# Attention, a rational feed-forward and a soft mixture of experts: expert weights held in thirteen places and moved in pairs, and the last matmuls in another order

**Trace summary.** One profiled execution on the slowest core, in us unless ns is written; L12 is line 12 of the kernel. 1 busy time (PEld: TensorE's weight loads), 2 busy tenths in 40 slices (PEclk: granted clock), 3 DMA queues, 4 the chain that ended last, 5 costly groups with the idle time before them and its releaser, 6 DMA issues.

```text
span 522.9 us, 15793 instructions
## 1 busy us (share of the span) xinstructions
PE 505.4 (97%) x6568; PEld 380.8 (73%) x6568; DVE 439.8 (84%) x821; ACT 399.3 (76%) x776; POOL 0.2 (0%) x4
## 2 busy tenths in 40 slices
PE   7899999999999999999999999999999999999984
PEld 7667777877787787778777777877787787643442
DVE  5898999999999999999999999999999999751132
ACT  1878989888988988898888889888988988821122
POOL 0000000000000000000000000000000000000000
PEclk9999999999999999999999999999999999999998
DMA  8982275345113221312221231322113125999998
GB/s 338 419 347 102 84 263 199 119 172 182 43 62 104 60 85 62 104 43 72 92 81 65 61 105 44 96 68 79 68 61 103 47 79 207 414 408 410 409 404 363
DMA packets 23398, 85.29 MB, mean 163 GB/s; under 512 B 2592, under 2 KB 2720, under 8 KB 21408
## 3 DMA queue, kind: packets, MB, share of 16 engines
q1 hardware_dynamic: 23184, 84.09, 43.9%
q10 hardware_dynamic: 144, 0.20, 0.1%
HBM read 77.99 MB, written 6.29 MB: 161 GB/s over the span
## 4 chain that ended last, share of the span: by engine, by line
PE 90%; DMA 4%; ACT 2%; DVE 1%; SPq 1%; issue 1%; DVEq 0%; ACTq 0%
PE hb L407 18%; PE hb L409 17%; PE hb L408 17%; PE gb L337 9%; PE sl L454 4%; PE at L337 4%; PE mb L431 4%; PE at L384 3%; PE at L360 3%; DMA place<-w 2%; DMA g<-w_in 2%; PE at L597 1%; PE hb L597 1%; PE mb L439 1%; PE hb L343 1%; SPq L256 1%
## 5 line engine op out<-in xcount | busy, mean ns | idle before, releaser
L407 PE MATMUL hb<-w_hi,x_hi 128*128 128x512 f32 x384 | 162.8, 424 | 1.6 <-DVE x_lo L924 1.6
L409 PE MATMUL hb<-w_hi,x_lo 128*128 128x512 f32 x384 | 152.0, 396 | 0.0
L408 PE MATMUL hb<-w_lo,x_hi 128*128 128x512 f32 x384 | 151.5, 394 | 0.0
L716 ACT ACTIVATE hs<-hb 128x512 f32<-128x512 f32 x96 | 57.1, 595 | 48.3 <-PE hb L409 47.0
L409 PEld LDWEIGHTS hb<-w_hi,x_lo 128*128 128x128 f32 x384 | 72.3, 188 | 17.7
L407 PEld LDWEIGHTS hb<-w_hi,x_hi 128*128 128x128 f32 x384 | 72.3, 188 | 15.9 <-issue 2.0
L408 PEld LDWEIGHTS hb<-w_lo,x_hi 128*128 128x128 f32 x384 | 72.6, 189 | 11.8
L933 DVE SCALAR_TENSOR_TENSOR h<-h,few,ab 128x512 f32<-128x512 f32 x96 | 71.8, 748 | 10.6 <-ACT h L720 10.4
L938 DVE SCALAR_TENSOR_TENSOR tt<-tt,cst,hs 128x512 f32<-128x512 f32 x96 | 72.2, 752 | 3.4
L725 ACT ACTIVATE h<-h,few 128x512 f32<-128x512 f32 x96 | 70.2, 731 | 5.8 <-DVE h L933 4.4
L948 DVE SCALAR_TENSOR_TENSOR g<-tt,cst,h 128x512 f32<-128x512 f32 x96 | 71.5, 746 | 2.3 <-ACT h L729 0.2
(11 more groups left out here) (150 smaller groups left out, 539.8 us busy)
## 6 DMA issues: line engine op xcount, KB each, us to landing
place<-w SPq DMA_DIRECT2D x60, 512.0 KB, 9.3
v_in<-v_windows SPq DMA_DIRECT2D x24, 520.0 KB, 3.6
kw<-k_windows SPq DMA_DIRECT2D x24, 512.0 KB, 4.4
qT<-q_t SPq DMA_DIRECT2D x24, 256.0 KB, 2.8
wout<-w_out_t SPq DMA_DIRECT2D x4, 1024.0 KB, 15.2
wout<-w_out SPq DMA_DIRECT2D x4, 1024.0 KB, 7.8
g<-w_in SPq DMA_DIRECT2D x3, 1024.0 KB, 10.7
out_dram<-o_c SPq DMA_DIRECT2D x6, 512.0 KB, 4.6
```

The costliest lines, as they stand in the source:

```text
L407: mm(o, x_hi[:, p, xs], w_hi[:, f, kd, :], start=kd == 0, stop=False)
L408: mm(o, x_hi[:, p, xs], w_lo[:, f, kd, :], start=False, stop=False)
L409: i = mm(o, x_lo[:, p, xs], w_hi[:, f, kd, :], start=False, stop=kd == KD - 1)
```

**Old kernel.**

- median of 3 runs: 524.55 us (524.44 to 525.28)
- profiled execution, its own time: 524.7 us
- its span, first to last instruction: 522.9 us
- TensorE busy: 505.4 us, 97%
- VectorE, ScalarE busy: 439.8 us, 399.3 us
- bytes moved: 85.29 MB
- granted TensorE clock, mean: 0.997 of full speed

**Computes.**

```python
# attention, per chunk c of 32 rows
scores = scale * np.matmul(q_c, k_full.transpose(0, 1, 3, 2))
a = np.exp(scores - np.max(scores, axis=-1, keepdims=True))
out[:, :, c_start:c_end] = np.matmul(a / (np.sum(a, axis=-1, keepdims=True) + 1e-09), v_full)
# feed-forward, w_in (512, 2048), w_out (2048, 512)
h = x @ w_in
x = (P(h) / (Q(h) + 1e-6)) @ w_out
# mixture: phi (512, 32), w1 (8, 512, 1024), w2 (8, 1024, 512)
logits = x @ phi
d = softmax over tokens of logits; c = softmax over slots of logits
slot_input = d.T @ x
slot_out[e] = np.maximum(slot_input[e] @ w1[e], 0.0) @ w2[e]
return c @ slot_out
```

**Modification.**

1. The dynamic DMA scratch is made smaller (1024 instead of the default), and `early` grows from 9216 to 13312 elements a partition, so from 9 pieces to 13. `part` and `dT` give up their own tiles and share the columns of `cst` that held `phi`, which is not read after the start. For that `part_copy` waits for `dk_psum` too, the last transpose of `dT`.
2. The weights lie in DRAM as pairs of experts, and a pair of pieces is moved by one transfer of 1 MB with rows of 8 KB (`load_pair`). There are 22 pairs, 44 places, so 11 whole stages; two of the pairs lie in two places and are loaded by two transfers. A stage beyond the eleventh waits once for `stage_used`. The last stage is loaded in four transfers with 4 KB rows, where before there were eight with rows of 2 KB.
3. TensorE's tail has another order: stage 8 ahead of the second transposes, `slot_rows(0)` in the middle of stage 13, and the first `combine` in three groups of four outputs, between the stages 13, 14 and 15. The second `combine` has seven PSUM banks instead of five.

```diff
-        early = sb("early", [P, 9216])
+        early = sb("early", [P, 13312])
-        part = sb("part", [P, P])
-        dT = sb("dT", [P, P])
+        part = dT = cst[:, 2 * P:2 * P + KD * NS]
...
-        EARLY, ATT, WF, LATE, LEFT_G, TMP = 9, 3, 16, 2, 2, 3
+        EARLY, ATT, WF, LATE, LEFT_G, TMP = 13, 3, 16, 2, 2, 3
+        pairs = [in_early + QB * i for i in range(0, EARLY - 1, 2)]
+        pairs += [(in_early + QB * (EARLY - 1), in_att), in_att + QB]
+        for f in range(0, FC):
+            pairs += [in_hi + QB * 2 * f, in_lo + QB * 2 * f]
+        pairs += [in_att + QB * ATT, in_g, in_tmp, in_wout, in_wout + 2 * QB, (in_tmp + 2 * QB, in_wout + 7 * QB)]
+        RING = 2 * len(pairs)
+        STAGES = RING // 4
...
-        o_bank = [at[:, 0, :], at[:, 1, :], gb[:, :], at[:, 2, :], sl[:, :]]
+        o_bank = [at[:, 0, :], at[:, 1, :], gb[:, :], at[:, 2, :], sl[:, :], hb[:, 0, :], hb[:, 1, :]]
+        o_banks = (5, 7)
...
+            def load_pair(stage, x, part=None):
                 i = stage - 8
+                src = w1[2 * (stage // 4) + x, stage % 4] if i < 0 else w2[i // 4, 2 * (i // 2 % 2) + x, i % 2]
+                at_once = ring[2 * (stage % STAGES) + x]
+                if part is None and at_once:
+                    sp.dma_start(at_once[:, :], src).then_inc(stage_ready[stage], 16)
+                    return
+                for half in (range(2) if part is None else (part,)):
+                    sp.dma_start(place(stage, 2 * x + half), src[:, QUARTER * half:QUARTER * half + QUARTER]
+                                 ).then_inc(last_ready if part else stage_ready[stage], 16)
...
             expert_hidden(1, 3)
+            expert_out(8)
             expert_turns(1)
-            for stage in range(8, 13):
+            for stage in range(9, 13):
                 expert_out(stage)
+            expert_out(13, (0, 1))
             slot_rows(0)
-            expert_out(13)
-            combine(0)
+            expert_out(13, (2, 3))
+            combine(0, 0)
             expert_out(14)
-            expert_out(15)
+            combine(0, 1)
+            expert_out(15, (0, 1))
+            combine(0, 2)
+            expert_out(15, (2, 3))
             slot_rows(1)
-            combine(1)
+            for a in range(PAIRS // 4):
+                combine(1, a)
...
                 need(act, lT_psum, n)
+                need(act, dk_psum, n)
                 A(part[:, :], l_bank(n)[:, 0:P], ACT.Copy).then_inc(part_sb, 1)
...
-    nc = _bacc.Bacc("TRN2", target_bir_lowering=False, num_devices=1)
+    nc = _bacc.Bacc("TRN2", target_bir_lowering=False, num_devices=1, dynamic_dma_scratch_size=1024)
```

More of the change, by code:

```diff
@@ L22, in build @@
     FT = F // P
-    E, _, _, FE = w1.shape
+    E, FE = 2 * w1.shape[0], w1.shape[3] // 2
     NS = 4 * E
@@ L103, in build, with place, landings @@
             "w_hi", "w_lo", "qT", "hs", "early", "g", "wout"))
-        EARLY, ATT, WF, LATE, LEFT_G, TMP = 9, 3, 16, 2, 2, 3
+        EARLY, ATT, WF, LATE, LEFT_G, TMP = 13, 3, 16, 2, 2, 3
         assert offset["x_hi"] >= in_att + ATT * QB and offset["hs"] >= in_att + (ATT + LATE) * QB
         assert offset["early"] >= in_tmp + TMP * QB and offset["wout"] >= in_early + EARLY * QB
[L107 to L119, removed]
+        pairs = [in_early + QB * i for i in range(0, EARLY - 1, 2)]
[5 more added lines that the diff above has]
+        STAGES = RING // 4
+        assert RING % 4 == 0
+        ring, ring_halves = [], []
+        for i, o in enumerate(pairs):
+            if isinstance(o, int):
+                t = nc.alloc_sbuf_tensor_at(f"place{i}", [P, 2 * QUARTER], f32, offset=o)
+                ring.append(t)
+                ring_halves.append([t[:, 0:QUARTER], t[:, QUARTER:2 * QUARTER]])
+            else:
+                ring.append(None)
+                ring_halves.append([nc.alloc_sbuf_tensor_at(f"place{i}_{x}", [P, QUARTER], f32, offset=o[x])[:, :]
+                                    for x in range(2)])
+        def place(stage, half):
+            return ring_halves[2 * (stage % STAGES) + half // 2][half % 2]
+        def landings(stage):
+            return sum(1 if ring[2 * (stage % STAGES) + x] else 2 for x in range(2))
         HC = DM // 2
@@ L247, in _ @@
         def _(sp):
-            def load_quarter(stage, c, part=None):
-                dst = place(stage, c)[:, :]
+            def load_pair(stage, x, part=None):
                 i = stage - 8
[L252 to L256, removed]
+                src = w1[2 * (stage // 4) + x, stage % 4] if i < 0 else w2[i // 4, 2 * (i // 2 % 2) + x, i % 2]
[6 more added lines that the diff above has]
+                                 ).then_inc(last_ready if part else stage_ready[stage], 16)
             def load_qk(n):
@@ L285, in _ @@
                 load_v(n)
-                if n < 7:
-                    for i in range(2 * (n - 2), min(2 * n - 2, EARLY)):
-                        load_quarter(i // 4, i % 4)
+                if n < 2 + EARLY // 2:
+                    load_pair((n - 2) // 2, n % 2)
+                elif n == 2 + EARLY // 2:
+                    sp.dma_start(place(3, 0), w1[0, 3][:, 0:QUARTER]).then_inc(stage_ready[3], 16)
                 if n == 4:
@@ L293, in _ @@
                     sp.dma_start(wout[:, 4 * f:4 * f + 4, :], w_out[:, 4 * f:4 * f + 4, :]).then_inc(wout_ready, 16)
[L295 to L314, removed]
+            sp.wait_ge(sc_psum, N)
@@ new lines, in _ @@
+            sp.dma_start(place(3, 1), w1[0, 3][:, QUARTER:2 * QUARTER]).then_inc(stage_ready[3], 16)
+            sp.wait_ge(o_psum, N)
+            sp.wait_ge(xT_psum, N)
+            load_pair(3, 1)
+            for f in range(FC):
+                sp.wait_ge(h_psum, (N - 1) * FC + f + 1)
+                load_pair(4 + f, 0)
+                load_pair(4 + f, 1)
+            load_pair(8, 0)
+            sp.wait_ge(slot_psum, N - 2)
+            load_pair(8, 1)
+            sp.wait_ge(g_done, N * FC)
@@ L315, in _ @@
+            load_pair(9, 0)
+            sp.wait_ge(si_psum, 1)
+            load_pair(9, 1)
+            sp.wait_ge(si_psum, 2)
+            load_pair(10, 0)
+            sp.wait_ge(si_psum, 4)
+            load_pair(10, 1)
+            for stage in range(STAGES, 15):
+                sp.wait_ge(stage_used, stage - STAGES + 1)
+                load_pair(stage, 0)
+                load_pair(stage, 1)
+            sp.wait_ge(stage_used, 15 - STAGES + 1)
             for part_of in range(2):
[L316 to L319, removed]
+                for x in range(2):
+                    load_pair(15, x, part_of)
@@ L593, in expert_hidden @@
                 stage = 4 * grp + kd
-                pe.wait_ge(stage_ready[stage], 64)
+                pe.wait_ge(stage_ready[stage], 16 * landings(stage))
                 for half in range(2):
@@ L620, in combine_turns, with expert_out @@
                 i.then_inc(cT_psum, 1)
-            def expert_out(stage):
+            def expert_out(stage, js=range(4)):
                 ch, grp, fth = (stage - 8) // 4, (stage - 8) // 2 % 2, stage % 2
                 cs = slice(HC * ch, HC * ch + HC)
-                pe.wait_ge(stage_ready[stage], 64)
-                for j in range(4):
+                if js[0] == 0:
+                    pe.wait_ge(stage_ready[stage], 32 if stage == 15 else 16 * landings(stage))
+                for j in js:
                     ft = 4 * fth + j
@@ L630, in expert_out @@
                     if stage == 15 and j == 2:
-                        pe.wait_ge(last_ready, 64)
+                        pe.wait_ge(last_ready, 32)
                     for c in range(4):
                         i = mm(y_bank[ch][grp][NS * c:NS * c + NS, 0:HC], hT[grp][:, ft, NS * c:NS * c + NS],
-                               place(stage, c)[:, HC * j:HC * j + HC], start=ft == 0, stop=ft == FET - 1)
-                i.then_inc(stage_used, 1)
+                               place(stage, c // 2 * 2 + j // 2)[:, HC * (2 * (c % 2) + j % 2):][:, 0:HC], start=ft == 0, stop=ft == FET - 1)
+                if js[-1] == 3:
+                    i.then_inc(stage_used, 1)
             def slot_rows(ch):
@@ L641, in slot_rows, with combine @@
                 mm(mb[:, cs], srep[:, :], so[:, cs], start=True, stop=True).then_inc(rep_psum, 1)
-            def combine(ch):
+            def combine(ch, a):
                 cs = slice(HC * ch, HC * ch + HC)
-                pe.wait_ge(s_kept, ch + 1)
-                if ch == 0:
+                if a == 0:
+                    pe.wait_ge(s_kept, ch + 1)
+                if ch == 0 and a == 0:
                     pe.wait_ge(hT_act, 2)
@@ L649, in combine @@
                     pe.wait_ge(cT_dve, 1)
[L650 to L664, removed]
+                nb = o_banks[ch]
+                for m in range(2):
+                    for r in range(4):
+                        j = 4 * a + r
+                        q = PAIRS * ch + (j - nb if j >= nb else -1)
```

(17 more changed lines are left out.)

**Outcome.** Change in run time: -0.82%.

The changed kernel takes 520.64 us (520.30 to 520.73, 4 runs), the kernel before 524.87 us beside it (524.44 to 525.28). The ratio is 0.9918 with a 95% interval of 0.9901 to 0.9936, so 4.3 us less. The span fell from 522.9 to 518.9 us.

What follows compares the result with a forecast made beforehand. Weight stream and TensorE were taken to bound the tail almost together. VectorE's step at 504.95 + 3.62 + 10.45 gave a 519.0 us span against 522.9, hence 520.6 us; range 519.4 to 522.1.

Steps and rivals of the forecast that it cites:

- What bounds the kernel before: Tail: weight and store transfers never rest, TensorE arrives within a microsecond or two; speeding up one alone gets little.
- VectorE's step: Tail, after stage 15's last matmuls: makes the slots' outputs ready; from 508.83 to 504.95 us, 3.9 us earlier.
- Four pieces fewer: Weight stream after 438.8: 48 pieces instead of 52, 5.1 us less; the extra early loads in tiles 6 to 8 cost nothing.
- Rows of 8 KB: Weight stream in the tail: 425 GB/s instead of 408, 1.235 us a piece instead of 1.285, for 40 pieces.
- The queue running dry: SyncE's wait on the first si_psum: a gap of 0 to 1.0 us, taken as 0.5; last weights land at 501.1.
- The shared scratch: Drain: the copy into part waits for dT's last transpose, +0.2 us, bounds 0 and 0.4; nothing in the loop.
- TensorE's order: TensorE's tail: idle times of 0.81 and 0.75 us go, evictions run under stages' matmuls; last half stage ends at 504.7.
- Behind it: End: first o_c store issued 3.62 us after VectorE's step, span ends 10.45 later; gain nothing, bounds 0 and 0.3.
- The throttled queue: Rival, tail: smaller scratch limits queued transfers, 28 each pay 2.4 us, 67 us more, some 584 us; 3%.
- The weights as the bound: Rival, tail: rate stays 408 GB/s and the queue runs dry, weights land at 504.9, 521.8 us; 15%.
- That group 2 does not wait: Rival, third group of the first combine: evictions done in time, end 1.0 us earlier, 519.6 us; 12%.

Runs made afterwards that it cites:

- the order alone: The kernel before with only TensorE's new tail order and the seven PSUM banks: 524.82 us, ratio 1.0000.
- nine-piece kernel: The changed kernel with nine early pieces instead of thirteen and the default scratch: 524.02 us, ratio 0.9979.
- 4 KB kernel: The changed kernel with each pair moved by two transfers with 4 KB runs instead of one with 8 KB: 520.57 us, ratio 0.9913.
- combined kernel: The changed kernel with right sums before left evictions, whole stage 15 before group three, two-output stores, separate spot for last partial sums: 519.44 us, ratio 0.9890.
- the hoist: The changed kernel with VectorE taking the first half of the right sums ahead of the left half's evictions: 520.33 us, ratio 0.9907.
- The loads alone: The changed kernel with TensorE's old tail order and five banks: 522.90 us, ratio 0.9968.

**Why the prediction was right, step by step.**

**What bounds the kernel before.** That the stream and TensorE arrive almost together is shown by the two halves of the change: 0 and 1.7 us apart, 4.3 together. With the order alone TensorE only waits longer for the stream. But I had the end follow VectorE's step at a fixed distance, and before the change it does not: with the order alone the step was 1.0 us later and the end the same. My own numbers would have said it: 52 pieces and the 6.3 MB of outputs are 33.6 MB, at 408 GB/s 82 us from 438.8, which ends at 521, where the DMA did end.

**Four pieces fewer.** Right as to place and hiding (slices 9 and 10 of the GB/s line). In the loop the tiles keep their time (ScalarE's part copy at 400.27, before 400.40). The nine-piece kernel shows that they are worth 2.4 to 3.2 us of the 4.3.

**Rows of 8 KB.** The rate rose, to 417 GB/s from 480 to 498 rather than my 425. That it would be hidden behind TensorE was my case, and the 4 KB kernel shows it.

**The queue running dry.** The share never fell below 0.91 in the windows of one microsecond from 465 to 469, so it hardly ran dry; the rate did fall, to 369 GB/s from 469 to 475 (see the end). The last weights landed at 501.7, where I had 501.1, and 2.4 us before their use at 504.12.

**The shared scratch.** I took 0.2 us, bounds 0 and 0.4. ScalarE's and TensorE's timelines in the drain of the changed kernel:

```profile
457.25 0.28 ACT L768 ACTIVATE cst<-hb 128x128 f32<-128x128 f32 x1 [0.98 <-PE mb L355]
```

```profile
456.80 0.33 PE L355 MATMUL mb<-cst 128*128 128x128 f32 x1
...
457.58 0.49 PE L457 MATMUL hb<-cst 128*128 128x128 f32 x2 [0.23 <-ACT cst L768]
```

From the transpose's start to TensorE's use of the copy there are 0.78 us; in the combined kernel, with its own spot, 0.46 (456.65 to 457.11). So the wait costs 0.32, more than I took, within its bounds. The releaser has changed from the logits (`PE hb`) to the transpose (`PE mb`), as the mechanism has it.

**TensorE's order.** Mechanism right, terms too small. I had VectorE's second step at 504.95; it came at 505.60. Half stages took 1.00 and not 0.87, groups 1.07 and not 0.96, the slot rows 0.63 and not 0.45, stage 14 between two groups 1.87 and not 1.73. I had divided long runs of equal matmuls; a piece of work that stands between others of another kind took 0.11 to 0.18 us more than its share of such a run, and the new order has several more such changes. By group 1 this had made TensorE 0.57 late (500.56, forecast 499.99), though stage 8 had started 0.22 early.

From there on the forecast's steps are the measured ones. Output 4 was evicted 1.16 behind the start of group 1 (501.72), output 6 was out at 503.01 (502.33 plus 0.68; forecast 502.44), and the last half stage started 1.11 behind that, at 504.12. So group 2 was held by the eviction, as I had said. The view of idle times does not show it, because three of the group's four outputs were under way meanwhile. These are windows of the matmuls on s_rows alone, just behind the start of group 0 and of group 2; the first number in brackets counts the matmuls, the second the loads of their weights:

```profile
497.66:497.90 0.24, 0.24 (x4) 0.24 (x8) 1.00 0.84 341
502.68:502.92 0.24, 0.24 (x3) 0.24 (x6) 1.00 1.09 410
```

Four outputs are worked on in the first, three in the second; the fourth starts at 503.06, as output 6 is out, 0.42 after the others. That is the difference between the 1.49 us of group 2 and the 1.07 of the others. VectorE's own queue then was the last bound, as forecast, by 0.3 us before TensorE (the hoist). What stage 8's new place and the split of the combination bring apart was not run.

**Behind it.** The first store of o_c was issued 3.61 us after that step (forecast 3.62). But from there to the end it took 9.7 us where I had 10.45, with a bound of 0.3 on that term. The bound was less than half of what came: before, these stores stood behind o_b in a full queue, now it is empty (33 GB/s at 509 to 510). The loads alone (9.5) and the nine-piece kernel (9.6) show the same. So a miss of 0.65 us late and one of 0.75 early cancel, and 520.6 against 520.64 is partly luck; the gain of about 4 us is not.

**The rivals.** The throttled queue is void: with the small scratch alone the tail moved 408 GB/s as before, and the changed kernel 417 from 480 to 498. The Trainium skill (DMA: Bandwidth & Descriptors, section SWDGE vs HWDGE vs iDMA) says that the hardware path never touches the rings that the software path keeps in SBUF; these runs agree. The weights as the bound: void at thirteen early pieces, true at nine. That group 2 does not wait did not come about: it waited 0.42 us.

**What to carry to other kernels.**

When a transfer stream and an engine reach the end of a kernel almost together, an edit to one of them can measure as nothing (the order alone, 0) and the other as a part (the loads alone, 1.7 of 4.3 us); so test them together before you throw one away. In a stream that feeds stages, add to each stage's landing the work behind it: the largest sum decides, and it need not be that of the last stage, nor of the first at which the engine waits. An engine that shows no idle time can still be held: where several outputs are under way at once, count them. And when the outputs' stores are the last thing, ask when the first of them can start and what stands in front of it in the queue, before making the engines faster.

**What the runs showed that I had not expected.**

- A wait of 2.45 us on TensorE (the order alone) was followed by a granted clock of 0.53 and 0.50 from 498 to 501, where a wait of 0.75 in the kernel before, and of 1.20 in the nine-piece kernel, was not followed by any fall that the records show.
- The stream of pairs has a slow stretch: 369 GB/s from 469 to 475 in the changed kernel, at a DMA share of 0.99. With runs of 4 KB the same stretch moves 405 GB/s. All the other kernels with pairs have it too (365 to 390 GB/s), those with single pieces do not (404 to 408). The 8 KB rows are faster before and after it (424 GB/s from 440 to 460, 417 from 480 to 498). The cause was not tried and stays open.

```profile
469.00:475.00 6.00, 5.94 (x58) 1.86 (x61) 0.00 (x0) 0.28 (x1) 0.00 (x0) 1.00 0.99 369
```

```profile
469.00:475.00 6.00, 5.94 (x55) 1.90 (x58) 0.00 (x0) 0.28 (x1) 0.00 (x0) 1.00 1.02 405
```

The first row is the changed kernel's window, the second that of the kernel with runs of 4 KB.
